# Two expert blocks of batch 0's most frequent expert started during batch 1's attention

## The edit

During the tiles of batch 1 VectorE finds batch 0's experts, TensorE counts them, and the most frequent one (the "star") is chosen. Its first 256 tokens of batch 0 make two blocks. SyncE loads the star's weights from tile 8 on, GpSimd splits them and gathers the two blocks (the factors come later, from a copy in memory). The first block's tokens are transposed and split in the last tile. All other tokens go through the tables as before, beside these two blocks; their routing matmuls and vector operations are placed between the two blocks' work. Several tiles change their place in SBUF, k_all has its tile dimension outside the head pairs, and the tile loops of batch 1 are unrolled on TensorE and ScalarE. The star comes first in the order of the experts.

```diff
-    NBLK = NT + E - 1
+    PEEL = 2
+    NBLK = NT + E - 1 + PEEL
     NSLOT = NBLK + 2
+    C = E + 1
+    FAR_RANK = 4096.0
...
+            def load_star(which):
+                for half in range(2):
+                    rows = slice(2 * half, 2 * half + 2)
+                    sp.dma_start(w1_land[:, rows, :].rearrange("p (o k) f -> p o k f", o=1),
+                                 w1_v[:, bass.ds(which, 1), rows, :]).then_inc(w1_loaded[half], 16)
+                sp.dma_start(w2_land[:, :, :].rearrange("p (o k) n -> p o k n", o=1), w2_v[:, bass.ds(which, 1), :, :]).then_inc(w2_loaded, 16)
...
+                if n == 7:
+                    sp.wait_ge(f_cleared, 1)
+                    sp.dma_start(x_dram[0:S, DM:XW].rearrange("(n p) w -> p n w", p=P), factor[:, 0:TB, :]).then_inc(f_zeroed, 16)
+                if n == 8:
+                    sp.wait_ge(star_ready, 1)
+                    load_star(sp.value_load(star_table[0:1, 0:1], min_val=0, max_val=E - 1))
...
             sp.wait_ge(factor_ready, 1)
+            sp.wait_ge(gathered, 16 * PEEL)
             sp.dma_start(x_dram[:, DM:XW].rearrange("(n p) w -> p n w", p=P), factor[:, :, :]).then_inc(f_stored, 16)
-            def load_expert(kth, which, first=False):
-                if not first:
-                    sp.wait_ge(gathered, 48)
-                    sp.wait_ge(w1_split, KD * kth)
-                    sp.sem_inc(waited, 1)
+            sp.dma_start(f_dram.rearrange("(n p) w -> p n w", p=P), factor[:, :, :]).then_inc(f_stored, 16)
+            def load_expert(kth, which):
+                sp.wait_ge(gathered, 48)
+                sp.wait_ge(w1_split, KD * kth)
+                sp.sem_inc(waited, 1)
                 for half in range(2):
                     rows = slice(2 * half, 2 * half + 2)
-                    if half:
-                        sp.wait_ge(gathered, 16)
                     sp.dma_start(w1_raw[:, rows, :].rearrange("p (o k) f -> p o k f", o=1), w1_v[:, bass.ds(which, 1), rows, :])\
                         .then_inc(w1_loaded[half], 16)
-                if not first:
-                    sp.wait_ge(w2_split, KF // 2 * kth)
-                    sp.sem_inc(waited, 1)
-                sp.wait_ge(gathered, 32)
+                sp.wait_ge(w2_split, KF // 2 * kth)
...
+            def gather_star(i):
+                pool.indirect_dma_start(out=xg[:, :], out_offset=None, in_=x_dram[0:S, :],
+                                        in_offset=bass.IndirectOffsetOnAxis(ap=star_idx[:, i:i + 1], axis=0))\
+                    .then_inc(gathered, 16)
+            def split_star_w1(kk):
+                pool.wait_ge(w1_loaded[kk // 2], 16)
+                pool.tensor_copy(w1_hi[:, kk, :], w1_land[:, kk, :]).then_inc(w1_hi_ready, 1)
+                pool.wait_ge(w1_hi_ready, kk + 1)
+                pool.tensor_tensor(w1_lo[:, kk, :], w1_land[:, kk, :], w1_hi[:, kk, :].bitcast(F32), ALU.subtract)\
+                    .then_inc(w1_split, 1)
+            def split_star_w2(kk):
+                rows = slice(2 * kk, 2 * kk + 2)
+                pool.wait_ge(w2_loaded, 16)
+                pool.tensor_copy(w2_hi[:, 0, rows, :], w2_land[:, rows, :]).then_inc(w2_hi_ready, 1)
+                pool.wait_ge(w2_hi_ready, kk + 1)
+                pool.tensor_tensor(w2_lo[:, 0, rows, :], w2_land[:, rows, :], w2_hi[:, 0, rows, :].bitcast(F32),
+                                   ALU.subtract).then_inc(w2_split, 1)
+            for kk in range(KD):
+                split_star_w1(kk)
+            for i in range(2):
+                pool.wait_ge(x_stored[i], 16 * (TB // 2))
+            pool.wait_ge(f_zeroed, 16)
+            pool.wait_ge(star_idx_ready, 1)
+            gather_star(0)
+            for kk in range(KF // 4):
+                split_star_w2(kk)
+            pool.wait_ge(xcur_ready, 1)
+            gather_star(1)
+            for kk in range(KF // 4, KF // 2):
+                split_star_w2(kk)
             pool.sem_inc(y_free, 1)
+            pool.wait_ge(f_stored, 32)
+            for i in range(PEEL):
+                pool.indirect_dma_start(out=f_star[:, i, :], out_offset=None, in_=f_dram,
+                                        in_offset=bass.IndirectOffsetOnAxis(ap=star_idx[:, i:i + 1], axis=0))\
+                    .then_inc(f_gathered, 16)
             for i in range(2):
                 pool.wait_ge(x_stored[i], 16 * (NT // 2))
-            pool.wait_ge(f_stored, 16)
-            gather(0)
-            gather(1)
-            gather(2)
             pool.wait_ge(table_ready, 1)
             blocks = pool.value_load(table[0:1, T_NB:T_NB + 1], min_val=NT, max_val=NBLK)
+            gather(2)
+            gather(3)
             pool.wait_ge(rows_ready, 1)
-            with pool.Fori(1, blocks) as i:
+            store(0)
...
+            def split_star_x():
+                act.wait_ge(xe_turned, 1)
+                copy(xe_hi[:, :, :], bank[3][:, :].rearrange("p (k c) -> p k c", k=KD)).then_inc(xe_hi_ready, 1)
...
+                    if c == 3 and last == 2:
+                        split_star_x()
...
+            relu(0)
+            split_x(1)
+            split_h(0)
+            relu(1)
             act.wait_ge(table_ready, 1)
             blocks = act.value_load(table[0:1, T_NB:T_NB + 1], min_val=NT, max_val=NBLK)
-            next_kth = act.value_load(table[0:1, T_KTH + 1:T_KTH + 2], min_val=0, max_val=E - 1)
-            split_w1(0, between=lambda: split_x(0))
-            relu(0)
-            split_x(1)
+            next_kth = act.value_load(table[0:1, T_KTH + 2:T_KTH + 3], min_val=0, max_val=E - 1)
+            split_h(1)
+            split_gv(0, 32)
+            split_x(2)
             with act.If(next_kth > 0):
                 split_w1(next_kth)
-            split_w2(0)
-            split_h(0)
-            with act.Fori(1, blocks) as i:
+            split_gv(1, 32)
+            split_o(0, 16)
+            with act.Fori(2, blocks) as i:
...
+            def count_star():
+                pe.wait_ge(star_onehot, 1)
+                for t in range(TB + 1):
+                    last = pe.matmul(bank[3][:, 0:(TB + 1) * E], (ones if t else before)[:, :],
+                                     flat[:, (NT - t) * E:(NT - t + TB + 1) * E], start=(t == 0), stop=(t == TB))
+                last.then_inc(star_counted, 1)
+            def place_star():
+                pe.wait_ge(star_hots, 2)
+                for i in range(PEEL):
+                    for t in range(TB):
+                        last = pe.matmul(bank[3][:, 2 * i:2 * i + 2], star_hot[:, t, i, :], star_val[:, t, :],
+                                         start=(t == 0), stop=(t == TB - 1))
+                last.then_inc(star_placed, 1)
+            def turn_star_x():
+                pe.wait_ge(xcur_ready, 1)
+                for kk in range(KD):
+                    last = pe.transpose(bank[3][:, kk * P:(kk + 1) * P], x_cur[:, kk * P:(kk + 1) * P], ident[:, :])
+                last.then_inc(xe_turned, 1)
...
+                    if c == 2 and n == TB + 1:
+                        count_star()
+                    if c == 2 and n == TB + 3:
+                        place_star()
+                    if c == 2 and last == 2:
+                        turn_star_x()
...
+            up(0, 0, (0,))
+            pe.wait_ge(logit_ready, NT - 1)
+            turn_attended(NT - 1, 1)
+            up(0, 0, (1,))
+            gate_logits(NT - 1)
+            up(0, 0, (2, 3))
+            turn_x(1)
+            rank()
+            turn_h(0)
+            up(1, 0)
+            down(0, 0)
+            tokens()
+            turn_h(1)
+            down(1, 0, range(0, KF // 2))
             pe.wait_ge(table_ready, 1)
             blocks = pe.value_load(table[0:1, T_NB:T_NB + 1], min_val=NT, max_val=NBLK)
-            turn_x(0)
-            up(0, 0)
-            turn_x(1)
-            turn_h(0)
-            with pe.Fori(1, blocks) as i:
+            turn_x(2)
+            down(1, 0, range(KF // 2, KF))
+            up(2, pe.value_load(table[0:1, T_KTH + 2:T_KTH + 3], min_val=0, max_val=E - 1))
+            turn_x(3)
+            turn_h(2)
+            with pe.Fori(3, blocks) as i:
...
+            def peel(n, c):
+                own = slice(0, TB)
+                if (n, c) == (TB + 1, 1):
+                    dve.wait_ge(consts_made, 1)
+                    dve.wait_ge(logit_ready, TB)
+                    first_best(0).then_inc(star_onehot, 1)
+                if (n, c) == (TB + 1, 3):
+                    dve.wait_ge(star_counted, 1)
+                    dve.tensor_copy(star_cnt, bank[3][:, 0:(TB + 1) * E].rearrange("p (t e) -> p t e", e=E)).then_inc(star_read, 1)
+                    dve.wait_ge(star_read, 1)
+                    step(dve.tensor_reduce(count_max[:, :], star_cnt[:, TB, :], AX.X, ALU.max))
+                    step(dve.tensor_scalar(star_eq[:, :], star_cnt[:, TB, :], count_max[:, 0:1], None, ALU.is_ge))
```

(180 more changed lines are left out.)

181 lines of the change are left out of this document (104 added, 77 removed).

## What the kernel has to compute

```python
scores_l_m = np.where(mask_l, scale * q @ k.T, -1e9)          # |i - j| < 16
scores_s = scale * q @ k_sum.T + log(32)                       # k_sum: max over 32 keys
a = softmax(concat(scores_l_m, scores_s)); x = a @ concat(v, v_sum)
...
logits = x @ w_gate; e_idx = argmax(logits, 1)                 # x: 1536 x 512, 8 experts
for e in range(8):                                            # w1[e]: 512x1024, w2[e]: 1024x512
    mask = e_idx == e
    out[mask] = gate_w[mask, None] * eom[mask, e, None] * (np.maximum(x[mask] @ w1[e], 0) @ w2[e])
...
return (sigmoid(x @ w_gate2) * (x @ w_val)) @ w_out            # 512 -> 1536 -> 512
```

## Where the time went without the edit

| | before |
|---|---|
| median of 3 runs | 627.17 us |
| the profiled execution | 625.36 us, span 623.7 us |
| TensorE matmul busy | 582.2 us (93%) |
| VectorE busy | 299.1 us (48%) |
| ScalarE busy | 253.0 us (41%) |
| GpSimd busy | 69.3 us (11%) |
| mean granted TensorE clock | 0.973 |
| stores of an expert block's result | 13 |
| loads of expert weights | 6 of 1024 KB, 3 of 2048 KB |
| GpSimd subtract or add, 128x512 f32 | 1268 ns each |
| GpSimd copy, 128x768 f32 | 826 ns each |

### One profiled run, no edit

One profiled execution on the slowest core, in us unless ns is written; L12 is line 12 of the kernel. 1 busy time (PEld: TensorE's weight loads), 2 busy tenths in 40 slices (PEclk: granted clock), 3 DMA queues, 4 the chain that ended last, 5 costly groups with the idle time before them and its releaser, 6 DMA issues.

```text
span 623.7 us, 9837 instructions
## 1 busy us (share of the span) xinstructions
PE 582.2 (93%) x3052; PEld 495.1 (79%) x3053; DVE 299.1 (48%) x688; ACT 253.0 (41%) x554; POOL 69.3 (11%) x126
## 2 busy tenths in 40 slices
PE   5898999925799999999999999999999999999995
PEld 4698899924588888888888888888888888888884
DVE  7566577666526522552246443444444334344431
ACT  4656667522514421451243333334333343333321
POOL 5530500002111110101000000002000002000002
PEclk9999999955899999999999999999999999999999
DMA  8795243026831631136105333334333333433301
GB/s 250 166 266 131 78 119 101 35 54 210 279 118 44 235 126 34 40 112 197 39 35 169 101 101 101 102 93 155 84 92 101 101 102 117 139 90 94 90 10 67
DMA packets 97771, 71.41 MB, mean 114 GB/s; under 512 B 33744, under 2 KB 82896, under 8 KB 97744
## 3 DMA queue, kind: packets, MB, share of 16 engines
q1 hardware_dynamic: 94544, 60.52, 33.1%
q0 software_dynamic: 3200, 10.55, 4.8%
HBM read 61.30 MB, written 9.75 MB: 114 GB/s over the span
## 4 chain that ended last, share of the span: by engine, by line
PE 84%; SPq 4%; DVE 4%; DMA 3%; ACT 2%; issue 1%; POOL 0%; DVEq 0%; POOLq 0%
PE bank L1145 11%; PE bank L1147 10%; PE bank L1146 10%; PE bank L1156 5%; PE bank L1158 5%; PE bank L1157 5%; PE bank L1091 4%; PE bank L1092 4%; PE bank L1093 4%; PE bank L903 4%; PE bank L1072 3%; PE bank L1071 3%; PE bank L1070 3%; PE bank L911 2%; PE bank L1079 2%; PE bank L938 2%
## 5 line engine op out<-in xcount | busy, mean ns | idle before, releaser
L1502 DVE TENSOR_TENSOR hid<-bank,sig 128x512 f32<-128x512 f32 x36 | 24.9, 692 | 138.0 <-PE bank L1147 138.0
L1145 PE MATMUL bank<-x_hi,w_hi_g 128*128 128x512 f32 x144 | 56.5, 392 | 0.0
L1147 PE MATMUL bank<-x_hi,w_lo_g 128*128 128x512 f32 x144 | 56.1, 389 | 0.0
L1158 PE MATMUL bank<-w_hi_o,hid_lo 128*128 128x512 f32 x144 | 56.0, 389 | 0.0
L1146 PE MATMUL bank<-x_lo,w_hi_g 128*128 128x512 f32 x144 | 56.0, 389 | 0.0
L1145 PE MATMUL bank<-x_hi,w_hi_v 128*128 128x512 f32 x144 | 56.0, 389 | 0.0
L1146 PE MATMUL bank<-x_lo,w_hi_v 128*128 128x512 f32 x144 | 56.0, 389 | 0.0
L1147 PE MATMUL bank<-x_hi,w_lo_v 128*128 128x512 f32 x144 | 56.0, 389 | 0.0
L1156 PE MATMUL bank<-w_hi_o,hid_hi 128*128 128x512 f32 x144 | 56.0, 389 | 0.0
L1157 PE MATMUL bank<-w_lo_o,hid_hi 128*128 128x512 f32 x144 | 56.0, 389 | 0.0
L665 ACT ACTIVATE probs<-probs,neg_max 128x184 f32<-128x184 f32 x96 | 42.2, 440 | 32.7 <-DVE neg_max L1267 32.5
(11 more groups left out here) (211 smaller groups left out, 1192.5 us busy)
## 6 DMA issues: line engine op xcount, KB each, us to landing
stage_g<-in_moe_w_gate_dram SPq DMA_DIRECT2D x36, 256.0 KB, 3.1
stage_v<-in_moe_w_val_dram SPq DMA_DIRECT2D x36, 256.0 KB, 3.7
stage_o<-in_moe_w_out_dram SPq DMA_DIRECT2D x36, 256.0 KB, 2.7
w_raw<-in_moe_w_dram SPq DMA_DIRECT2D x6, 1024.0 KB, 5.0
w_raw<-in_moe_w_dram SPq DMA_DIRECT2D x3, 2048.0 KB, 9.3
y_tokens<-y_cur POOLq DMA_DIRECT2D x13, 256.0 KB, 2.3
q_in<-in_q_dram SPq DMA_DIRECT2D x12, 256.0 KB, 3.1
k_raw<-in_k_dram SPq DMA_DIRECT2D x16, 192.0 KB, 3.7
```

What stands on the lines that cost most here:

```text
L1145: pe.matmul(bank[w][:, :], w_hi[u][w][:, cols], x2_hi[:, tg, kk, :], start=(kk == 0), stop=False)
L1147: last = pe.matmul(bank[w][:, :], w_lo[u][w][:, cols], x2_hi[:, tg, kk, :], start=False, stop=(kk == KD - 1))
L1158: last = pe.matmul(bank[2 + t][:, :], hid_lo[u][:, rows], w_hi[u][2][:, :], start=False, stop=stop)
```

## Timing with the edit

The edit saved 2.7% of the run time.

The changed kernel takes 610.13 us, the median of 4 runs (609.06 to 611.48), against 627.15 us of the kernel before (4 runs now): the ratio is 0.973, 95% interval 0.9708 to 0.9751. It is faster by 17.0 us. The profiled execution has a span of 608.1 us against 623.7.

What follows compares the result with a forecast made beforehand. TensorE was taken to bound attention, then to be idle or slow for 30 us around the expert blocks. Less 8 us (later attention 3, added matmuls 2, stall 3), 22 us saved from 627.2 gives 605 us, 8 in 10 between 598 and 614.

Steps and rivals of the forecast that it cites:

- the saving in the expert stage: Between attention and the expert blocks: two early star blocks cover 30 us in which TensorE is idle or slow.
- The stall at the third block: After the two early blocks (24.6 us): the routing chain, interleaved with splits, makes TensorE stall about 3 us.
- Attention's end: Tiles 7 to 10: some forty added vector operations, 11 us in all, fill VectorE; attention ends about 3 us later.
- The named way to slower: Last tiles: stretched GpSimd splits delay the first star block; 12 us more attention, 20 us stalls, 631 us; slower 0.06.

## Afterwards

### Why the prediction was right or wrong

**The direction and the saving in the expert stage: right.** The prediction said that TensorE's idle and slow time between attention and the expert blocks, 30 us, would be covered by two early blocks of the most frequent expert, less 2 us of added matmuls and 3 us of stall, so 25 us. Measured from VectorE's last attended tile to the last block's hidden transposes, the kernel went from 186.8 to 160.3 us: 26.5 us. The period of a block stayed at 12.3 us and their number at 13.

**The stall at the third block: about right.** TensorE waited 1.8 us for the third block's tokens and 1.6 us for the hidden values of the second, 3.4 us against 3.

**Attention's end: mis-sized.** The prediction had attention end 3 us later, from some forty added VectorE operations in four tiles. Attention ended 10.8 us later. The step that failed is this term of 3 us: it priced the added operations at about 0.25 us each, near what they take alone (0.16 to 0.2 us for most), while GpSimd's splits of the expert's weights (a copy and a subtract for each part) ran beside them. It did name sharing between the two engines, but the other way round, as splits that VectorE stretches so that the first block comes late. The splits were not stretched: they took 1.04 and 2.36 us an operation here, as did the same two operations put beside the attention of the kernel before, where VectorE has little that they hold. VectorE's operations were. With the splits moved behind attention, the last three tiles took 20.6 us instead of 29.3 us; with the splits left out altogether, 20.6 us again; with only the second half of them moved, 24.2 us. The kernel before takes 19.2 us there. So the splits are 8.7 of the 10.2 us that these tiles grew by, and the added work itself costs 1.5 us in these tiles and as much in the two tiles before them (17.6 us against 16.1), the 3 us that were forecast. The first seven tiles took 0.9 us less than in the kernel before, which no run explains.

**The main cause of what was not gained** is therefore this: while a GpSimd copy or subtract of 128x1024 ran, VectorE operations with all operands in SBUF that were issued during it ended only with it, within 0.3 us, a 128x6 comparison in 1.85 us instead of 0.17 and, just behind these tiles, the copy of a block's tokens (128x512) in 1.83 instead of 0.42. RECIPROCAL (128x8, 0.20 us), memsets (0.06) and operations on one element per partition (0.15) were not held. In the last three tiles this added 7.35 us to VectorE's busy time. VectorE hands TensorE the transposed probabilities and the attended tile, so TensorE stood idle 5.1 us instead of 0.8, 4.2 of them waiting for attended tiles. After such waits its granted clock fell: behind a wait of 2.0 us it was 0.50 between 119 and 121 us, which is 1.2 GHz instead of 2.4, and its mean over the three tiles was 0.88, against 1.00 without the splits. TensorE's busy time was 4.5 us longer. About 1.0 us of that is four more matmuls of the first expert block, which the changed kernel does before its last attended tile and the kernel without the splits after it; the other 3.4 us go with the lower clock. So half of the 8.7 us is waiting, and most of the other half is clock. The Trainium skill, "SBUF — State Buffer", section "Who interferes with whom", says that VectorE and GpSimd have one port pair between them, that whoever starts first keeps it for its whole instruction, and that a VectorE instruction in a two-port mode or with two SBUF inputs is kept out. The rows looked at agree: tensor_scalar on two to eight elements per partition, the copy, and the operations with two SBUF inputs were held (128x6 in 1.85 us), and those with an input in PSUM were not (128x512 in its usual 0.69 us). The runs show that the splits are the cause; that the port pair is the reason is the skill's account.

**The total.** Forecast 605 us, measured 610.1: the expert stage's 26.5 us less 10.2 us in the last three tiles less 0.6 us before them are the 15.7 us of the two traces (17.0 us between the medians); the forecast was 25 less 3. The time fell inside the range of 598 to 614 because the range was wide enough for a loss of about 8 us that was not foreseen. With no splits in the kernel and the weights loaded early it took 605.8 us. In its trace 7.6 of the 8.6 us won in the three tiles reached the end of the blocks, and 2.5 us were lost again before these tiles, so that it lies this near the forecast is in part chance.

**The named way to slower did not come about.** The first early block's gather was started at 118.9 us and its tokens were copied at 127.8 us, as soon as VectorE was through with the tile before. The splits were forecast to end by about 133 us; they ended at 136.4, still well before the first matmuls that need the last of them, at 148.2. The 631 us given for this way replaces 6 us of stall, where the forecast's own sum has 3; with 3 it would be 634.

**Moving the splits behind attention is no repair.** There they cost more than they save: with half of them there the kernel took 615.4 us, with all 620.1 us. About 3 us of each excess arise before the last three tiles, mostly where the granted clock was 0.83 for 10 us in these runs' traces and 1.00 in the changed kernel's, for a reason that is not known. Less these 3 us both kernels would still be slower than the changed one.

### What to carry to other kernels

Work given to an idle GpSimd beside a busy VectorE is not free, and its price is not its own duration: count the VectorE operations of the same stretch that have all operands in SBUF, for each may last as long as what is left of the GpSimd operation. A short operation is hurt most for its length (0.17 us became 1.85, 0.42 became 1.83), and where VectorE feeds TensorE the loss may come a second time as a lower clock. Where few such operations stand in the stretch, GpSimd's work may cost nothing. In a trace look for small operations of many times their usual duration whose ends coincide with another engine's.

### What the runs showed of the hardware that was not expected

- With little to hold, GpSimd's work was harmless: with six copy and subtract pairs (20.4 us of GpSimd work) beside the attention of the kernel before, one VectorE operation for each tile was held (0.25, 0.81 and 0.95 us instead of 0.17), and the kernel took the same time, ratio 0.9999.
- RECIPROCAL of 128x8 from and to SBUF took its usual 0.20 us while a GpSimd subtract ran, and a TENSOR_SCALAR on one element per partition its usual 0.15 us while a GpSimd cast ran; one of 128x6 was held for 1.85 us.
- A gather of 128 rows, 3.5 us from issue to landing in the median and 6.9 at most in the changed kernel, took 11.35 us behind 4 MB of loads issued 5 us before it on the same engine's queue, and 7.74 us with those loads issued 9 us before it.
- After waits of TensorE of the same length (1.9 us for the fourth attended tile) the granted clock stayed at 1.00 in the changed kernel and fell to 0.50 from 64 to 66 us in the run with all splits late.
